# Reordering masks, output transposes and block fetches in a chunked recurrence with two expert layers

### What does this kernel compute?

```python
for t in range(S):                       # B, H, S, D = 4, 8, 768, 40
    y[:, :, t] = einsum('bhd,bhde->bhe', r_t, state)
    Sa = einsum('bhde,bhe->bhd', state, a_t)
    state = state * w_t[:, :, None, :] - einsum('bhd,bhe->bhde', Sa, b_t) \
            + einsum('bhd,bhe->bhde', v_t, k_t)
x = y.transpose(0, 2, 1, 3).reshape(B * S, H * D)
for e in range(E):                       # N, D, E, F = 3072, 320, 8, 1024
    out[mask_e] = gate[mask_e] * (relu(x[mask_e] @ w1[e]) @ w2[e])
```

### What does the change do?

SyncE: the two stores of the solved blocks count on one semaphore, and the eight fetches of T and the four of the diagonal blocks are one group on one semaphore, issued after both stores have landed; join_first waits for all twelve. GpSimd: in a slot, mask_m(2j) goes behind scale_run of k and the first mask_gk. TensorE and ScalarE: turn_y and x_out go from the odd chunk, ahead of solved, to the end of the even chunk, and use PSUM pair 0 instead of pair 2; the waits that guarded the old buffer go, and state_natural of the odd chunk gets one for the new.

```diff
--- before.py
+++ after.py
@@ -66,7 +66,7 @@
 BLK = 16
 NBLK = C // BLK
 SOLVE_STEPS = 2 * (BLK - 1) + 1
-T_DMAS = 2 * NBLK
+T_DMAS = 3 * NBLK
 RUN = 2 * NPAIR * CC
 WAYS = ((0, 0), (0, 1), (1, 0), (1, 1))
 CLEAR_PARTS = 4
@@ -263,8 +263,6 @@
         g_landed = sem("g_landed")
         solve_step = sem("solve_step")
         t_sent = sem("t_sent")
-        tn_sent = sem("tn_sent")
-        d_landed = sem("d_landed")
         t_landed = [sem("t_landed_even"), sem("t_landed_odd")]
         t_turned = sem("t_turned")
         rows_set = sem("rows_set")
@@ -411,7 +409,7 @@
                 sp.dma_start(t_dram[k % 2].rearrange("h n x s t -> (h n x) (s t)"),
                              T_rows[:, k % 2].rearrange("p s t -> p (s t)")).then_inc(t_sent, 16)
                 sp.dma_start(tn_dram[k % 2].rearrange("h n x t s -> (h n x) (t s)"),
-                             T_nat[:, k % 2].rearrange("p t s -> p (t s)")).then_inc(tn_sent, 16)
+                             T_nat[:, k % 2].rearrange("p t s -> p (t s)")).then_inc(t_sent, 16)
 
             def fetch_t(k):
                 u = 2 * k % 4
@@ -422,13 +420,11 @@
                             "q c o a t -> q (c o a) t"),
                         t_dram[k % 2, h, n, :, :, data_at:data_at + HALF].rearrange("x s t -> s x t")
                         ).then_inc(t_landed[k % 2], 16)
-
-            def fetch_d(k):
                 for h, n in blocks:
                     if n % 2 == 0:
                         sp.dma_start(D_nat[rows_of(h, n), :, :],
                                      tn_dram[k % 2, h, n].rearrange("x t s -> t x s")
-                                     ).then_inc(d_landed, 16)
+                                     ).then_inc(t_landed[k % 2], 16)
 
             def clear_sorted(n):
                 s, m = divmod(n, CLEAR_PARTS)
@@ -458,14 +454,12 @@
                     if solve_set >= 2:
                         sp.wait_ge(t_landed[solve_set % 2], 16 * T_DMAS * (solve_set // 2))
                     send_t(solve_set)
-                    sp.wait_ge(t_sent, 16 * (solve_set + 1))
+                    sp.wait_ge(t_sent, 32 * (solve_set + 1))
                     if solve_set >= 2:
                         sp.wait_ge(ut_ready, 2 * solve_set - 2)
-                    fetch_t(solve_set)
-                    sp.wait_ge(tn_sent, 16 * (solve_set + 1))
                     if solve_set >= 1:
                         sp.wait_ge(t16_ready, solve_set)
-                    fetch_d(solve_set)
+                    fetch_t(solve_set)
                     if solve_set >= 2:
                         sp.wait_ge(y_ready, 2 * solve_set - 2)
                     load_two(r_in[solve_set % 2], rT, solve_set, rv_landed[solve_set % 2])
@@ -596,12 +590,12 @@
                         scale_a(u)
                     pool.wait_ge(bk_landed[gram_set % 2], 64 * (gram_set // 2 + 1))
                     scale_run(gram_set, b_in[gram_set % 2], b_scaled)
-                if 0 <= j < NK:
-                    mask_m(2 * j)
-                if grams:
                     scale_run(gram_set, k_in[gram_set % 2], k_scaled)
                 if nats:
                     mask_gk(2 * nat_set)
+                if 0 <= j < NK:
+                    mask_m(2 * j)
+                if nats:
                     mask_gk(2 * nat_set + 1)
 
             last_token = pool.to_reg(N - 1)
@@ -733,7 +727,7 @@
                 t, s = set_of(k)
                 for b in range(2):
                     copy(x_all[:, (2 * s + b) * NT + t, 0:DM].rearrange("p (a o d) -> p a o d", a=NPAIR, o=2),
-                         pair[2][:, b, :].rearrange("p (a o d) -> p a o d", a=NPAIR, o=2)[:, :, :, 0:D], x_copied)
+                         pair[0][:, b, :].rearrange("p (a o d) -> p a o d", a=NPAIR, o=2)[:, :, :, 0:D], x_copied)
 
             for j in SLOTS:
                 nats, grams = live_sets(j + 1, j + 2)
@@ -757,8 +751,6 @@
                     if chain:
                         u_out(u)
                         ut_out(u)
-                    if c == 1 and 0 < j <= NK:
-                        x_out(j - 1)
                     if c == 1 and nats:
                         gk_out(u + 2)
                         t16_out(j + 1)
@@ -766,6 +758,8 @@
                         m_out(u)
                     if c == 1 and nats:
                         q_out(j + 1)
+                    if c == 0 and 0 < j <= NK:
+                        x_out(j - 1)
 
             for s in range(2):
                 if s == 1:
@@ -899,11 +893,7 @@
 
             def join_second(k):
                 pe.wait_ge(ga_copied, 2 * (k + 1))
-                pe.wait_ge(d_landed, 16 * NBLK * (k + 1))
-                if k >= 2:
-                    pe.wait_ge(x_copied, 2 * (k - 1))
-                else:
-                    pe.wait_ge(nat_copied, 2 * k + 2)
+                pe.wait_ge(nat_copied, 2 * k + 2)
                 for m in range(2):
                     for x in range(CC * H):
                         for h in range(2):
@@ -962,6 +952,8 @@
                 if u:
                     pe.wait_ge(u_copied, 2 * u)
                     pe.wait_ge(ut_copied, u)
+                if k and c:
+                    pe.wait_ge(x_copied, 2 * k)
                 for b in range(2):
                     for a in range(NPAIR):
                         at = (b * NPAIR + a) * D
@@ -1016,7 +1008,7 @@
                 elif k + 1 < NK:
                     pe.wait_ge(t16_copied, 4 * (k + 2))
                 else:
-                    pe.wait_ge(x_copied, 2 * k)
+                    pe.wait_ge(m_copied, u)
                 for b in range(2):
                     for a in range(NPAIR):
                         at = (b * NPAIR + a) * C
@@ -1055,11 +1047,11 @@
 
             def turn_y(k):
                 pe.wait_ge(y_done, 2 * (k + 1))
-                pe.wait_ge(nat_copied, min(2 * k + 6, NU))
-                pe.wait_ge(m_copied, min(2 * k + 3, NU))
+                pe.wait_ge(ut_copied, min(2 * k + 3, NU))
+                pe.wait_ge(u_copied, 2 * min(2 * k + 3, NU))
                 for b in range(2):
                     for a in range(NPAIR):
-                        last = nc.tensor.transpose(pair[2][:, b, a * P:(a + 1) * P], y_T[:, b, a, :], ident)
+                        last = nc.tensor.transpose(pair[0][:, b, a * P:(a + 1) * P], y_T[:, b, a, :], ident)
                 last.then_inc(x_ready, 1)
 
             pe.wait_ge(tables_in, TABLES_IN)
@@ -1095,8 +1087,6 @@
                             outputs(u - 1)
                         if nats:
                             join_first(j + 1)
-                        if 0 < j <= NK:
-                            turn_y(j - 1)
                     if chain:
                         solved(u)
                         if has_next(u):
@@ -1108,6 +1098,8 @@
                         inner(u)
                     if c == 1 and nats:
                         quotient(j + 1)
+                    if c == 0 and 0 < j <= NK:
+                        turn_y(j - 1)
 
             for s in range(2):
 
@@ -1257,8 +1249,7 @@
                 if k == 0:
                     dve.wait_ge(rows_set, 2)
                 if k >= 2:
-                    dve.wait_ge(t_sent, 16 * (k - 1))
-                    dve.wait_ge(tn_sent, 16 * (k - 1))
+                    dve.wait_ge(t_sent, 32 * (k - 1))
                 dve.wait_ge(g_landed, 16 * (k + 1))
                 base = SOLVE_STEPS * k
                 for t in range(1, BLK):
```

### What did one profiled run look like?

The page is one execution under the profiler, slowest core; times in us unless marked ns, Lnnn a source line. Parts: engine busy times, 40 slices in busy tenths (PEclk is TensorE's granted clock), DMA queues, the critical chain, the costliest instruction groups (busy, mean ns, idle before and its releaser), DMA issues.

```text
span 1374.7 us, 45515 instructions
## 1 busy us (share of the span) xinstructions
PE 1078.7 (78%) x19760; PEld 915.2 (67%) x19761; DVE 456.7 (33%) x867; ACT 286.8 (21%) x548; POOL 408.1 (30%) x350
## 2 busy tenths in 40 slices
PE   2278778878878888760899999997713999997996
PEld 1277767777777777520788888886303888886884
DVE  7554334544444330150223233231240232322321
ACT  0144333444443434310010110110100110100100
POOL 4453344433545412107022222121033122111211
PEclk9577687886887877885899999999856999999998
DMA  2344443534444211223133333332412313344110
GB/s 81 89 106 113 130 110 82 132 109 119 128 108 108 63 51 31 63 92 115 30 111 108 106 105 109 111 109 54 146 51 80 104 39 109 112 133 148 33 28 1
DMA packets 158725, 125.76 MB, mean 91 GB/s; under 512 B 91498, under 2 KB 136046, under 8 KB 158576
## 3 DMA queue, kind: packets, MB, share of 16 engines
q1 hardware_dynamic: 139216, 93.53, 24.6%
q10 hardware_dynamic: 12096, 14.09, 3.5%
q0 software_dynamic: 7264, 15.86, 3.3%
HBM read 89.57 MB, written 36.16 MB: 91 GB/s over the span
## 4 chain that ended last, share of the span: by engine, by line
PE 71%; POOL 8%; issue 6%; DVE 5%; DMA 4%; ACT 4%; SPq 1%; POOLq 0%; ACTq 0%; DVEq 0%
PE pair L1193 18%; PE pair L1174 16%; PE pair L1181 5%; POOL x_sorted L615 4%; POOL rvm L567 3%; PE bank L1045 3%; PE pair L1136 2%; PE pair L860 2%; PE pair L1026 2%; PE pair L1161 2%; PE bank L1052 2%; PE bank L956 2%; PE pair L925 2%; PE pair L894 2%; PE pair L911 2%
## 5 line engine op out<-in xcount | busy, mean ns | idle before, releaser
L1193 PE MATMUL pair<-abk_in,H_nat 128*128 x992 | 279.3, 434 | 1.7 <-DVE y_T L1446 1.7
L1174 PEld LDWEIGHTS pair<-y_T,rvm 128*128 128x128 f32 x1984 | 239.4, 198 | 20.9 <-issue 8.4
L1174 PE MATMUL pair<-y_T,rvm 128*128 128x128 f32 x1984 | 240.7, 281 | 9.8 <-DVE rvm L1431 7.4
L1193 PEld LDWEIGHTS pair<-abk_in,H_nat 128*128 128x128 f32 x992 | 183.5, 190 | 73.1 <-issue 3.0
L807 ACT ACTIVATE H_nat<-pair 128x512 f32<-128x512 f32 x62 | 37.0, 597 | 529.8 <-PE pair L1181 529.8
L1431 DVE COPY rvm<-AG 128x2560 f32 x62 | 95.2, 1536 | 100.9 <-issue 79.3
L567 POOL TENSOR_SCALAR_AFFINE_SELECT rvm<-rvm 64x1024 f32<-64x1024 f32 x48 | 79.0, 1646 | 112.6 <-ACT rvm L656 110.9
L1161 PE MATMUL pair<-table_sb,y_T 128*128 128x128 f32 x186 | 34.6, 296 | 92.5 <-DMA y_T<-x_sorted 92.5
L629 POOL DMA_INDIRECT out<-y_T,token_i x31 | 42.6, 1375 | 171.8 <-DVE y_T L1446 160.8
L1438 DVE TENSOR_SCALAR H_nat<-pair 128x512 f32<-128x512 f32 x62 | 42.7, 689 | 148.4 <-PE pair L1181 148.3
L553 POOL TENSOR_TENSOR AG<-abk_in,F_run 40x512 f32<-40x512 f32 x48 | 60.5, 1260 | 103.3 <-DVE T_nat L1275 84.0
(11 more groups left out here) (141 smaller groups left out, 1547.8 us busy)
## 6 DMA issues: line engine op xcount, KB each, us to landing
abk_in<-w SPq DMA_DIRECT2D x16, 1280.0 KB
y_T<-x_sorted ACTq DMA_DIRECT2D x62, 160.0 KB, 2.2
AG<-w SPq DMA_DIRECT2D x16, 512.0 KB
AG<-w SPq DMA_DIRECT2D x32, 256.0 KB
x_sorted<-empty SPq DMA_DIRECT2D x6, 1288.0 KB, 8.1
t_dram<-T_rows SPq DMA_DIRECT2D x12, 384.0 KB, 2.7
AG<-w SPq DMA_DIRECT2D x32, 128.0 KB
w_in<-wT SPq DMA_DIRECT2D x48, 80.0 KB
```

What stands on the lines that cost most here:

```text
L1174: mm(to, w1_now[:, par, k * F + m * P:k * F + m * P + P], xT[:, (0, 2 - m // 4)[k], :], start=(m % 4 == 0 and k == 0), stop=False, skip_gr ...
L1193: last = mm(bank[5][:, 0:DM], hidT[par][:, k, :], ring2[:, bass.ds(place, 1), k, :].rearrange("p a d -> p (a d)"), start=(k == 0), stop=(k ...
```

### How fast was the old version?

| | |
|---|---|
| median of 3 runs | 1378.34 us (1376.34 to 1378.51) |
| the profiled execution | 1376.34 us, span 1374.7 us |
| TensorE matmul busy | 1078.7 us (78%), 19760 instructions |
| VectorE / ScalarE / GpSimd busy | 456.7 / 286.8 / 408.1 us |
| 0 to 520 us (recurrence) | TensorE busy 377.0, VectorE 232.9, ScalarE 191.2, GpSimd 223.2 us; granted clock 0.77 |
| 520 to 930 us (first expert layer) | TensorE busy 343.9 us; granted clock 0.90 |
| 930 to 1374 us (second expert layer) | TensorE busy 357.7 us; granted clock 0.90 |

### Did it help?

The edit cost 1.2% of the run time.

| | before | after |
|---|---|---|
| median | 1377.34 us (1370.47 to 1378.51, 4 runs) | 1391.5 us (1387.97 to 1400.36, 4 runs) |
| ratio | | 1.0124, 95% interval 1.0095 to 1.0151: slower |
| profiled execution: its time, span | 1376.34, 1374.7 us | 1392.0, 1390.4 us |
| TensorE / VectorE / ScalarE / GpSimd busy | 1078.7 / 456.7 / 286.8 / 408.1 us | 1081.2 / 463.5 / 288.0 / 418.1 us |
| last slot's chain (right side of set 11) starts at | 541.46 us | 558.36 us |

TensorE's busy time is the same within 3 us; the last slot of the recurrence starts 16.9 us later, and the span is 15.7 us longer. So the loss lies in the recurrence. The ratio and its interval rest on more executions than the medians do (29 of the kernel after are on record), so it is not the quotient of the two medians, which is 1.010.

A forecast was written before the change was run, and what follows sets the result against it. The prediction took TensorE's in-order stream, stopped in most recurrence slots until GpSimd has masked M, to set the end. Terms: -12 (transposes) + 22 (later mask) + 2 (joined fetch) = +12 us, giving 1390 us, slower; range 1373 to 1402 us.

The forecast's parts named there:

- 12 us gained by moving eight transposes per set: TensorE, recurrence: 1.09 us of transposes leave the stretch behind the wait for M's mask; 1.1 us in 11 slots, -12 us.
- 22 us lost by that mask ending later: GpSimd, recurrence: scaling k and gram mask ahead of M's mask end it 3.2 us later; 7 slots counted, +22 us.
- 2 us lost by joining the fetches: Four more transfers ahead of the joining products; only the first set, with nothing to hide them, may lose 2 us.
- the forecast's mechanism: GpSimd and VectorE share time: both scans, scaling k, gram mask and M's mask run in series, 10.6 us from 265.40.
- The strongest way to the other side: Second scan waits behind M's mask, which ends under 0.5 us later; transposes win, 1371 us; chance of faster 0.2.
- The step that failed: TensorE idles ahead of M's mask, so transposes moved there save 1.1 us in each of 11 slots, about -12 us.

### Why the time came out as forecast, and which terms did not

The forecast was 1390 us, slower, from three terms: 12 us gained by moving eight transposes per set ahead of TensorE's wait for GpSimd's mask of M, 22 us lost by that mask ending later, and 2 us lost by joining the fetches. Measured were 1391.5 us against 1377.34 before, a ratio of 1.0124 (1.0095 to 1.0151), which is 17 us.

**The main cause** is GpSimd's new order together with VectorE's scans: TensorE waited 33.4 us in all for M's mask, against 11.2 before. With that order alone in the kernel before, the ratio was 1.0111 (1.0071 to 1.0152); with the old order put back in the changed kernel it was 1.0024 (1.0002 to 1.0047). GpSimd's operations and the scans hardly overlapped in this stretch: the mask of the gram products, which takes 1.38 us alone, took 5.26 with the rest of the first scan and the whole second scan (2.31 us) inside it, and a scan that takes 2.33 us took 3.98, of which 1.8 us fell beside GpSimd's scaling of k. The two operations put ahead of M's mask brought not only their own 3.6 us but pushed the mask behind both scans. This was the forecast's mechanism: it put M's mask 10.6 us behind the end of scaling b, and in the slot looked at it came 10.0 us behind, against 7.3 before. The strongest way to the other side that it named (the second scan waits its turn behind M's mask) did not happen: the second scan ran from 277.56, inside the gram mask, and M's mask began at 280.39. With the scans moved behind the output scaling, and GpSimd's new order kept, the kernel took 1380.09 us, ratio 0.9978 (0.9949 to 1.0007): the loss is gone. That separates the sharing from the mere length of GpSimd's list, though what the moved scans alone would give the kernel before was not run. The Trainium skill names such a contention in "GPSIMD Engine Reference", section Key points: GpSimd shares its SBUF interfaces with VectorE and contends with instructions that have two SBUF inputs. The trace agrees: the scans have two SBUF inputs, and the mask's extra 3.9 us are, within half a microsecond, the 4.3 us of the scans that fell into it.

**The size of that term** was 22 us, taken as 3.2 us in seven slots. As a wait it was right: from before to after the change TensorE's wait for the mask rose by 22.2 us, from 11.2 to 33.4; with the order alone changed it rose by 27, to 38.4. As time it was too large: the order alone cost 15 us (10 to 21). In the traces of before and after, the recurrence's last outputs start 14.4 us apart; this is 22.3 us more wait for the mask and 2.8 us more working time of TensorE, less 7.2 us of other waits and 3.6 us of issue gaps. The granted clock in the recurrence was 0.77 before and 0.76 after, so that it can be no more than a part of those 2.8 us.

**The 12 us gained by the transposes failed.** Moved alone, they gave a ratio of 0.9987 (0.9965 to 1.001), some 2 us. The step that failed said that TensorE idles ahead of the mask, so that work put there is free and its time is saved behind. First, there was less to fill than 1.1 us in each slot: the wait was 11.2 us in all, 3.6 of them in the last chunk, ahead of which no transposes were put, and it fell only by 4. Second, the time saved came back as issue gaps, in which TensorE waits for nothing that the profile's semaphores show: 55.9 us before, 71.2 us with the transposes moved, and again 72.9 us in the changed kernel with the old mask order. Where a long wait for the mask stood (order alone, and the whole change) they were 56.1 and 52.3 us. The gaps come at multiples of 127 or 128 matmuls with their weight loads, about 256 instructions, and a DMA queue of kind "instruction" moved 1.72 MB in 105 packets of 16 KB from 100 to 540 us, beside some 26,600 TensorE instructions. Every gap, 490 in eight traces, ended 1.17 to 1.81 us behind the end of such a packet. So TensorE waits in them for its next block of instructions. Between the starts of two successive blocks that it waited for, no trace has less than 3.3 us, and a semaphore wait inside a block counts towards that time: in the slot looked at, 0.90 us less wait for the mask made the block 0.20 us shorter and the gap 0.76 us longer. The Trainium skill says in "Runtime: NRT & Kernel Launch", section Instruction fetch mechanics, that instructions come in blocks of 16 KiB, 256 of them, and calls the cost mostly hidden. Block and spacing agree with the trace; the cost does not, since here the gaps are 52 to 78 us of a recurrence of some 570. That the gaps are the fetch is read from the times of gaps and packets; no run here took instructions away.

Priced by doing the transposes twice, the old place cost 5.2 us (1.5 to 9) for matmuls that take 12 to 13 us by their rows, and the new one about 4 us. So a matmul's own duration overstated, in both places, what its place on the path was worth. In the trace of the old place TensorE's working time did grow by 12.4 us; the issue gaps fell by 3 us and the wait for the mask by 2, and the recurrence's last outputs came 8.6 us later. The rest, down to the 5.2 us, is within the interval.

**The joined fetch** was put at 2 us, all in the first set. No run had it alone. The changed kernel with the old mask order has it and the kernel with the transposes alone has not; they stood at 1.0024 and 0.9987 on one chip, 5 us apart with intervals that just meet. In their traces the fetch of T began 2.7 to 5.3 us behind its store with the joined fetch, and 2.4 to 3.4 without; the joining matmuls came 14.8 us or more behind the store in both and did not wait for it. In the first set, where the 2 us were expected, they came 14.8 us behind it in both, so nothing was lost there. By the two intervals the two kernels differ by some 1 to 10 us; whether that is the fetch's, and how it arises, stays open.

The sum came near partly by luck, because errors met: the transposes gained 10 us less than forecast, and the order cost about 7 us less. By the parts alone, with ratios of 1.11% for the order, -0.13% for the transposes and 0.37% for the fetch, the change comes to 1.35%, against 1.24% measured and 0.9% forecast.

### What carries over to other kernels?

Before another engine's list is reordered, add up what the two engines that share time do in series up to the result that the critical engine waits for; here two short operations put ahead of a mask let both scans in as well. Moving the scans away from that stretch undid the loss, with GpSimd's order left alone. And a wait that is filled or shortened need not give its time back: look at what the engine does in the next microseconds (here it often waited for instructions at borders of 128 matmuls), and price a place by doubling the work in it, before its matmuls' own time is booked as a gain.

### What did the runs show of the hardware that was not expected?

The sharing works both ways and instruction by instruction: whichever began first held on. The scan that began at 273.18, while GpSimd was scaling, was 1.65 us longer than alone. The gram mask is two instructions of 0.66 us each when alone: the first began at 275.05, during the first scan, and took 2.56 us; the second began at 277.68, 0.12 us behind the second scan, and took 2.63. Not every VectorE instruction takes part: the multiplications at 272.14, with one input in PSUM, took 0.48 and 0.49 us beside GpSimd's scaling, as they do without it, and the scaling kept its 2.18 us.

TensorE's waits for instructions stretched to take up the removed waits, from 55.9 to 71.2 us, without any change in the number of its instructions (19,760 matmuls in both).
